# Chunked delta-rule attention: small triangular inverses moved from TensorE to VectorE by way of DRAM

**Trace summary.** The page is one execution under the profiler, slowest core; times in us unless marked ns, Lnnn a source line. Parts: engine busy times, 40 slices in busy tenths (PEclk is TensorE's granted clock), DMA queues, the critical chain, the costliest instruction groups (busy, mean ns, idle before and its releaser), DMA issues.

```text
span 2573.7 us, 42037 instructions
## 1 busy us (share of the span) xinstructions
PE 2501.1 (97%) x16476; PEld 2233.1 (87%) x16476; DVE 1185.0 (46%) x2237; ACT 873.6 (34%) x1898; POOL 429.8 (17%) x350
## 2 busy tenths in 40 slices
PE   6989889989999989999999999999999999999999
PEld 5888888878888869899999998999999998999998
DVE  5766557678777744443333333333333333333332
ACT  5857557756666631111111111111111111111111
POOL 7665547300000011000000000000000000000100
PEclk8989779989999989999999999999999999999999
DMA  1110101020000000000000000000000000000001
GB/s 65 38 44 22 43 23 37 2 86 13 0 0 0 0 25 25 25 1 25 25 1 25 25 1 26 11 15 26 1 25 26 1 25 26 1 25 25 1 13 62
DMA packets 13737, 55.26 MB, mean 21 GB/s; under 512 B 1408, under 2 KB 4608, under 8 KB 11648
## 3 DMA queue, kind: packets, MB, share of 16 engines
q10 hardware_dynamic: 6624, 37.10, 4.1%
q1 hardware_dynamic: 6944, 15.58, 1.9%
HBM read 47.95 MB, written 4.72 MB: 20 GB/s over the span
## 4 chain that ended last, share of the span: by engine, by line
PE 61%; issue 2%; DVE 0%; POOL 0%; DMA 0%; ACT 0%; SPq 0%; POOLq 0%; DVEq 0%
PE ex_y L51 30%; PE ex_h L51 30%; PE ex_logits L51 0%; DMA ex_fold<-fold 0%; POOL ex_w_lo L903 0%; POOL ex_col L917 0%; DVE ex_col L989 0%; DVE ex_r_lo L1038 0%; DVE ex_prob L986 0%; DVE ex_prob L998 0%; DVE ex_row L980 0%; DVE ex_row L984 0%; DVE ex_col L996 0%; DVE ex_acc L1019 0%; ACT ex_r_hi L952 0%
## 5 line engine op out<-in xcount | busy, mean ns | idle before, releaser
L952 ACT ACTIVATE ex_r_hi<-ex_h 128x512 fp32r<-128x512 f32 x384 | 229.0, 597 | 1250.0 <-PE ex_h L51 1250.0
L1038 DVE SCALAR_TENSOR_TENSOR ex_r_lo<-ex_h,ex_r_hi 128x512 fp32r<-128x512 f32 x384 | 265.4, 691 | 760.3 <-ACT ex_r_hi L952 759.7
L51 PE MATMUL ex_y<-ex_w_hi,ex_r_hi 128*128 128x384 f32 x1536 | 517.3, 337 | 0.9 <-DVE ex_r_lo L1038 0.9
L51 PE MATMUL ex_y<-ex_w_hi,ex_r_lo 128*128 128x384 f32 x1536 | 518.2, 337 | 0.0
L51 PE MATMUL ex_y<-ex_w_lo,ex_r_hi 128*128 128x384 f32 x1536 | 515.9, 336 | 0.0
L51 PE MATMUL ex_h<-x_hi,ex_w_lo 128*128 128x512 f32 x1152 | 456.3, 396 | 0.0
L51 PE MATMUL ex_h<-x_lo,ex_w_hi 128*128 128x512 f32 x1152 | 455.4, 395 | 0.0
L51 PE MATMUL ex_h<-x_hi,ex_w_hi 128*128 128x512 f32 x1152 | 449.1, 390 | 0.7 <-issue 0.4
L903 POOL TENSOR_TENSOR ex_w_lo<-ex_stage,ex_w_hi 128x512 fp32r<-128x512 f32 x96 | 123.7, 1290 | 1759.0 <-ACT ex_w_hi L937 1723.6
L1019 DVE SCALAR_TENSOR_TENSOR ex_acc<-ex_y,ex_prob,ex_acc 128x384 f32<-128x384 f32 x340 | 210.0, 618 | 279.8 <-PE ex_y L51 279.7
L51 PEld LDWEIGHTS ex_y<-ex_w_hi,ex_r_hi 128*128 128x128 f32 x1536 | 288.6, 188 | 18.8 <-DVE ex_r_lo L1038 1.4
(11 more groups left out here) (124 smaller groups left out, 3220.5 us busy)
## 6 DMA issues: line engine op xcount, KB each, us to landing
ex_stage<-w_exp ACTq DMA_DIRECT2D x15, 1536.0 KB, 6.3
at_qT<-q_t ACTq DMA_DIRECT2D x10, 512.0 KB, 4.1
out<-ex_acc SPq DMA_DIRECT2D x6, 768.0 KB, 3.5
at_v_in<-v ACTq DMA_DIRECT2D x11, 384.0 KB, 3.0
at_k_in<-k ACTq DMA_DIRECT2D x10, 384.0 KB, 4.8
de_stage<-w_in SPq DMA_DIRECT2D x8, 384.0 KB, 3.3
de_stage<-w_out SPq DMA_DIRECT2D x8, 384.0 KB, 3.2
ex_stage<-w_exp SPq DMA_DIRECT2D x2, 768.0 KB, 5.0
```

What stands on the lines that cost most here:

```text
L51: return nc.tensor.matmul(out, lhsT, rhs, start=start, stop=stop)
L952: nc.scalar.activation(r[tb % 2][0][:, j, :], h_bank[j][:], ACT.Relu).then_inc(hi_ready, 1)
L1038: nc.vector.scalar_tensor_tensor(out=r[tb % 2][1][:, j, :], in0=h_bank[j][:], scalar=0.0, in1=r[tb % 2][0][:, j, :].bitcast(F32), op0=ALU.max,
```

**Old kernel.**

| | before |
|---|---|
| median of 3 | 2574.84 us |
| span of the profiled execution | 2573.7 us |
| PE busy | 2501.1 us (97%), 16476 matmuls |
| DVE busy | 1185.0 us (46%), 2237 instructions |
| ACT busy | 873.6 us (34%), 1898 |
| POOL busy | 429.8 us (17%), 350 |
| DMA | 55.26 MB in 13737 packets, 1408 of them under 512 B |

**Reference program.**

```python
q, k, v: (4, 8, 768, 48); beta: (4, 8, 768)
k_n = k / (norm(k) + 1e-6)
state = 0
for t in range(768):
    y[t] = q[t] @ state
    v_old = k_n[t] @ state
    state = state + beta[t] * outer(k_n[t], v[t] - v_old)
x = y as (3072 tokens, 384 features)
h = x @ w_in;  g = h * tanh(softplus(h));  x = g @ w_out      # 384 -> 2048 -> 384
P = exp(x @ w_gate - max), rows and columns normalized 8 times
out = sum over 8 experts of P[:, e] * (relu(x @ w1[e]) @ w2[e])   # 384 -> 1024 -> 384
```

**Patch.** The blocks of 16 by 16 on the diagonal are no longer built by merge levels on TensorE. They are copied to DRAM (hop1) and read back with one block of one head per partition. VectorE inverts them there in four parts (base), they are stored into an image of T and Z in DRAM (hop2), and the image is loaded. TensorE merges three levels, T and Z in one step. Beta is applied where PSUM is evicted, instead of in a second scaled copy of the keys. The output leaves PSUM with tokens on partitions, and is then transposed. The halves of every second head's features are exchanged when v is loaded, and the rows of w_in are loaded in the matching order, by 17 transfers per piece. The loop over chunks is unrolled. The third number of an entry of the schedule tells for how many slots ahead the step works.

```diff
+LEVELS = [16, 32, 64]
...
 def attention_schedule():
...
+    merge = [(kind, i) for i in range(len(LEVELS)) for kind in ("X", "TZ")] + [("res", 0), ("corr", 0)]
     other = {
...
+        0: [("F1", 0, 1)],
+        1: [("F1", 1, 1)],
+        2: [("F2n", 0, 1)],
+        3: [("F2n", 1, 1)],
+        4: [("F2n", 2, 1)],
+        5: [("F2n", 3, 1), ("hop1", 0, 1)],
+        6: [("B2", 0, -1), ("RT", 0, 1), ("RT", 1, 1)],
+        7: [("B2", 1, -1)],
+        8: [("B3", 0, -1), ("RT", 2, 1), ("RT", 3, 1)],
+        9: [("B4", 0, -1), ("base", 0, 1)],
+        10: [("B3", 1, -1), ("B5", 0, -1), ("base", 1, 1)],
+        11: [("B4", 1, -1), ("base", 2, 1), ("square", 0, 2)],
+        12: [("B5", 1, -1), ("F2a", 0, 0), ("base", 3, 1), ("hop2", 0, 1), ("sum", 0, 2)],
+        13: [("F2a", 1, 0), ("root", 0, 2)],
+        14: [("F2a", 2, 0), ("B1", 0, 0), ("invert", 0, 2)],
+        15: [("F2a", 3, 0), ("B1", 1, 0), ("kn", 0, 2)],
...
+        def slots(merge, other):
+            for s in range(-AHEAD, NW + 1):
+                for name, i, ahead in SLOT:
+                    if 0 <= s + ahead < NW:
+                        if name == "M":
+                            merge(*i, s)
+                        else:
+                            other(name, i, s + ahead)
...
+            def load_v(s):
...
+                to, rows = pairs_of(v_in[s % W][:]), pairs_of(v[s // W, s % W])
+                sp.dma_start(to[:, :, 0, :], rows[:, :, 0, :]).then_inc(loaded_v[s % W], 16)
+                sp.dma_start(to[:, :, 1, D2:D], rows[:, :, 1, 0:D1]).then_inc(loaded_v[s % W], 16)
+                sp.dma_start(to[:, :, 1, 0:D2], rows[:, :, 1, D1:D]).then_inc(loaded_v[s % W], 16)
...
+            sp.wait_ge(tz_zero, 1)
+            for w in range(W):
+                sp.dma_start(hop_tz[w].rearrange("b r z h c -> (b r) z h c"), TZ[w][:]).then_inc(images_clear, 16)
...
+                if name == "hop1":
...
+                    sp.wait_ge(nAT_ready, G * (s + 1))
+                    for b in range(NB):
+                        sp.dma_start(hop_n[w][b].rearrange("h r c -> r h c"),
+                                     nAT[BS * b:BS * (b + 1), :, BS * b:BS * (b + 1)]).then_inc(hopped_n, 16)
+                    if s > 0:
+                        sp.wait_ge(base_done, s)
+                    sp.wait_ge(hopped_n, 16 * NB * (s + 1))
+                    sp.dma_start(base_in[:], hop_n[w].rearrange("b h r c -> (b h) (r c)")).then_inc(base_loaded, 16)
+                if name == "hop2":
...
+                    sp.wait_ge(base_cast, s + 1)
+                    if s < W:
+                        sp.wait_ge(images_clear, 16 * W)
+                    else:
+                        sp.wait_ge(tz_loaded[w], 16 * (s // W))
+                    for b in range(NB):
+                        for z in range(2):
+                            sp.dma_start(hop_tz[w][b, :, z, :, BS * b:BS * (b + 1)].rearrange("r h c -> h r c"),
+                                         base_out[UH * b:UH * (b + 1), z]).then_inc(hopped_tz, 16)
...
+                    sp.wait_ge(hopped_tz, 32 * NB * (s + 1))
+                    sp.dma_start(TZ[w][:], hop_tz[w].rearrange("b r z h c -> (b r) z h c")).then_inc(tz_loaded[w], 16)
+                    if s > 0:
+                        load_q(s)
...
+            for w in range(W):
+                last = nc.gpsimd.memset(TZ[w][:], 0.0)
+            last.then_inc(tz_zero, 1)
...
+                    if s >= W:
+                        pool.wait_ge(M_filled[i], m_count(s - W, ("res", 0)))
+                    nc.gpsimd.tensor_tensor(of_group(NT[s % W], i), of_group(nAT, i), four(ident), ALU.add).then_inc(NT_ready, 1)
...
+                    nc.gpsimd.tensor_tensor(rest[:], of_group(nAT, i), of_group(NT[s % W], i), ALU.subtract).then_inc(rest_ready, 1)
+                    pool.wait_ge(rest_ready, per_group(s, i))
+                    if s >= W:
+                        pool.wait_ge(M_filled[i], m_count(s - W, ("res", 0)))
+                    nc.gpsimd.tensor_tensor(of_group(RT[s % W], i), rest[:], four(ident), ALU.subtract).then_inc(RT_ready, 1)
...
+                    if kind == "TZ":
+                        act.wait_ge(M_filled[g], m_count(s, step))
+                        nc.scalar.copy(new_halves(i, TZ[s % W], g),
+                                       M_bank[g][:].rearrange("p (z q c) -> p z q c", z=2, c=LEVELS[i])).then_inc(M_drained[g], 1)
...
+                    if kind == "res":
+                        act.wait_ge(M_filled[g], m_count(s, step))
+                        nc.scalar.copy(of_group(E, g), bank4(M_bank[g])).then_inc(M_drained[g], 1)
...
+                if name == "hop2":
+                    act.wait_ge(base_done, s + 1)
+                    if s > 0:
+                        act.wait_ge(hopped_tz, 32 * NB * s)
+                    t = base[:].rearrange("p (t j) -> p t j", t=BS)
+                    nc.scalar.copy(base_out[:, 0], t)
+                    nc.scalar.copy(base_out[:, 1], t.rearrange("p t j -> p j t")).then_inc(base_cast, 1)
...
+                    if kind == "X" and i < NL - 1:
+                        dve.wait_ge(M_filled[g], m_count(s, step))
+                        nc.vector.tensor_tensor(split_cols(of_group(X[i], g), i, 0), merged(i, M_bank[g]),
+                                                split_cols(four(merge_mask[:, i, :]), i, 0), ALU.mult).then_inc(M_drained[g], 1)
+                    if kind == "corr":
+                        dve.wait_ge(M_filled[g], m_count(s, step))
+                        nc.vector.scalar_tensor_tensor(out=of_group(inv, g), in0=of_group(TZ[s % W][:, 1], g), scalar=2.0,
+                                                       in1=bank4(M_bank[g]), op0=ALU.mult, op1=ALU.add).then_inc(M_drained[g], 1)
...
+                    nc.vector.tensor_copy(view(into, BS, [step]), view(whole, 1, [step])).then_inc(base_step, 1)
...
+                for q in range(pairs):
+                    skip = q * step[0]
+                    last = nc.vector.tensor_tensor(
+                        cube[:, q * n ** 3:(q + 1) * n ** 3].rearrange("p (t j r) -> p t j r", t=n, j=n),
+                        bass.AP(whole.tensor, whole.offset + skip + n, [whole.ap[0], [1, n], [0, n], [BS, n]]),
+                        bass.AP(into.tensor, into.offset + skip, [into.ap[0], [0, n], [1, n], [BS, n]]), ALU.mult)
+                last.then_inc(base_step, 1)
+                dve.wait_ge(base_step, done + at + 1)
+                nc.vector.tensor_reduce(square, cube.rearrange("p (x r) -> p x r", r=n), AX.X, ALU.add).then_inc(base_step, 1)
...
+                for q in range(pairs):
+                    skip = q * step[0]
+                    half = square[:, q * n * n:(q + 1) * n * n]
+                    last = nc.vector.tensor_tensor(
+                        cube[:, q * n ** 3:(q + 1) * n ** 3].rearrange("p (t j r) -> p t j r", t=n, j=n),
+                        bass.AP(into.tensor, into.offset + skip + n * (BS + 1), [into.ap[0], [BS, n], [0, n], [1, n]]),
+                        bass.AP(half.tensor, half.offset, [half.ap[0], [0, n], [1, n], [n, n]]), ALU.mult)
+                last.then_inc(base_step, 1)
...
+                for q in range(pairs):
+                    skip = q * step[0]
+                    last = nc.vector.tensor_reduce(
+                        bass.AP(into.tensor, into.offset + skip + n * BS, [into.ap[0], [BS, n], [1, n]]),
+                        cube[:, q * n ** 3:(q + 1) * n ** 3].rearrange("p (t j r) -> p t j r", t=n, j=n), AX.X, ALU.add)
+                last.then_inc(base_done if 2 * n == BS else base_step, 1)
...
+                        dve.wait_ge(O_filled[b], o_count(b, "F2n", i, s))
+                        for a in range(2):
+                            h = 4 * i + 2 * a + b
+                            last = nc.vector.scalar_tensor_tensor(
+                                out=nAT[:, h, :], in0=O_bank[b][:, a * P:(a + 1) * P], scalar=beta_of(s)[:, h:h + 1],
+                                in1=nupper, op0=ALU.mult, op1=ALU.mult)
+                            if a == 1:
+                                last.then_inc(O_drained[b], 1)
+                    dve.wait_ge(O_drained[1], o_count(1, "F2n", i, s))
+                    dve.sem_inc(nAT_ready, 1)
...
+                    dve.wait_ge(O_filled[2 + i], o_count(2 + i, "B2", i, s))
+                    u = cols8(O_bank[2 + i])
+                    by = beta_of(s)[:, H * i:H * i + H].unsqueeze(2)
+                    nc.vector.tensor_tensor(U[i][:], u, by.to_broadcast([P, H, D]), ALU.mult).then_inc(O_drained[2 + i], 1)
...
+                    if at == 0 and g == 0:
+                        if s == 0:
+                            pe.wait_ge(units_ready, 1)
+                        pe.wait_ge(tz_loaded[s % W], 16 * (s // W + 1))
+                    if at == 0:
+                        pe.wait_ge(NT_ready, per_group(s, g))
...
+                        if kind == "X":
```

(161 more changed lines are left out.)

503 lines of the change are left out of this document (238 added, 265 removed).

**Outcome.** New time over old: 1.0894, so slower.

The changed kernel takes 2805.86 us (median of 4, 2803.24 to 2812.72) against 2576.7 us (2573.01 to 2580.28) for the kernel before on the same runs: a ratio of 1.0894, 95% interval 1.0876 to 1.0911. It is 229 us slower, where 2608 us was forecast and 2710 was the upper end of the range.

The account below looks back on a forecast made before the run. TensorE at the full clock was taken to bound attention, the first 520 us. The terms were 2574.8 - 12 (slots) + 35 (first inverse, zeroing TZ) + 10 (dense weights) = 2608 us, range 2530 to 2710.

Parts of the forecast that it names:

- front matmuls: At the start of the added chain in each slot: front matmuls and their evictions, about 10 us by estimate.
- the chain: Added in each slot, must close before the next slot's first merge, which waits for TZ: 39 us, 42 with allowance.
- the inverse 6 us: VectorE inverse in each slot: some 25 dependent small operations and four near the size of those of 0.4 us.
- the twelve slots 12 us shorter: Attention slots: the matmul saving mostly turns into a wait; about 1 us a slot remains, 12 in all.
- both trips through DRAM: Each slot: eight stores, landing and load, together 9 us; later sixteen stores, 5.2 plus 3.2, and a load, about 5.
- allowance of 3 us for the short runs: In each slot's transfers: 3 us added for 6,144 runs of 64 and 32 bytes, making 39 us into 42.
- TensorE at the full clock: Attention, first 520 us: at the full clock TensorE is busy 57.9 of 60 us, so it bounds this stretch.
- 42.9 us a slot: Attention before the change: 42 transposes in 300 us, six a slot, give seven slots; TensorE alone would then need 34.4.
- price of 53 ns each: Each slot: 160 of 352 fp16 matmuls removed at about 53 ns (40.6 us over 767), so 8.5 us.
- eight matmuls fewer and eight more: TensorE in each slot: eight fewer transposes and eight more narrow matmuls about cancel.
- forecast 35: Outside the slots: first inverse has nothing to hide behind, GpSimd zeroes TZ before the first square; about +35 us.
- forecast of 10: Dense stage's start: first weights need 17 transfers of 0.33 us instead of one, twice; about +10 us.

Follow-up runs that it names:

- run 16: Not a follow-up run: "run" is a verb here, for narrow matmuls that come 16 in a row instead of 8; no time belongs to it.

**Why the forecast of 2608 us was wrong, and what made the kernel slower.**

**The main cause is the loop from one slot's T and Z to the next slot's, which the change adds, together with the place of the inverse in VectorE's program.** The twelve slots took 160 us more, and in the middle of attention one took 58.5 us. The front matmuls, the store of the blocks, the inverse on VectorE, the store of its result and the load of T and Z have to follow one another inside a slot, and TensorE waits for the end. The largest part of the loss lies in one piece of it. With the four parts of the inverse put together and ahead of the other slot's work on VectorE, and nothing else changed, the kernel took 2693 us instead of 2806. The stretch from the loading of the blocks to the first store of the inverses shrank by 11.7 us and the slot by 11.8, and TensorE's wait for T and Z fell from 23.2 us in 240 to 2.1. That is 113 of the 229 us.

With constant T and Z, so that the merges wait for no result, and the inverse left where it was, the kernel took 2725 us, 81 less. With both changes it took 2669. Counted from 2725, the early inverse is thus worth 56 us even where nothing waits for it: it also stood in the way of other work, and how was not tested.

**The forecast saw the chain and mis-sized one term of it.** It added up the chain from T and Z to the next T and Z, gave the inverse 6 us and no wait in it, and arrived at 42 us a slot. Measured in one slot were 22.3 us: 8.0 us from the landing of the blocks until VectorE reached them in its program, and 14.3 us for the four parts. The inverse's own instructions were 8.4 of the 14.3; between them stood one state update and two outputs (x_lo), and the first output waited 4.0 us for ScalarE. The forecast priced the instructions and not the queue that they stand in, and it priced them low: in one piece, in the reordered kernel, they took 9.8 us. The front matmuls took 13.0 us instead of 10. The forecast had the twelve slots 12 us shorter and they were 160 longer: 172 of the 198 us that it missed by. The other 26 lie outside the slots.

**The price of the transfers was right, in part by luck.** Forecast were 22.4 us for both trips through DRAM and an allowance of 3 us for the short runs. Measured were 8.5 + 14.1 = 22.6 us. Two errors cancel in it: sixteen stores were issued in 7.9 us where 5.2 was forecast, and a store of 256 runs of 32 bytes landed in 1.7 us where 3.2 was. The Trainium skill, DMA: Bandwidth & Descriptors, Specifications, puts the smallest transfer for line rate at 512 B. The runs here lie below that, and with 8 KB a store the landing shows no cost from it; whether the longer issue comes from the short runs was not tested. The Trainium skill, DMA: Bandwidth & Descriptors, Anatomy of one DMA — SWDGE (gpsimd) path, gives about 2.0 us as the fixed cost of one DMA on GpSimd's path. The small ones here, on SyncE's, landed in 1.7 to 2.0 in the median.

**TensorE at the full clock was assumed, and it ran at 0.63.** The forecast showed a stretch at clock 1.00 and took its 42.9 us a slot, and from it 34.4 after the change, from another one, in which the kernel before has slots of two kinds: 36.5 us at clock 1.00 and 53 to 54 us at 0.72 to 0.74, with the same matmuls in each. A slot at the full clock was never 42.9 us long; that figure lies near the mean of the two kinds. The long ones, with about 6 us of idle time and then some 20 us at 0.50, are as many as the turns of the chunk loop, which the change unrolls. The forecast gave the unrolling no term, and no run isolated it.

In the changed kernel TensorE was busy 182 of 240 us at 0.63, and 16 narrow matmuls took 3.54 us at a granted 0.50 and 1.91 us at 1.00. What this costs depends on what else waits. With unused wide fp16 matmuls put between the narrow ones the clock rose to 0.82 and the time fell by 18 us, which fits TensorE's work being part of the loop. With the early inverse they raised the clock from 0.64 to 0.86 and the time did not change (2693 to 2699 us): once TensorE is quicker, the loop sets the slot. Without them TensorE's work at half clock is about as long as the loop, for with the merges waiting for nothing a slot still took 45.8 us instead of 46.7. Only when the merges waited for no result did the higher clock help, by 35 us, from 2669 to 2634 us, although TensorE did 32 matmuls a slot more. So the clock is a second cause, of at least 35 us where no loop holds the slot, and it lies hidden behind the first. The Trainium skill, TensorE: Matmul & The Clock Gate, Part 1, says that "the default state is throttled, and activity releases the throttle"; the runs agree in that matmuls added between the narrow ones raised the granted clock. It was at 0.50 also where the trace shows TensorE busy 4.00 of 4.00 us, on narrow fp32 matmuls (304 to 308 us).

**Where the low clock comes from is settled in part.** It isn't the idle gap at the start of the slot: with twelve matmuls put in there the clock was 0.65 and the time 2814 us. It isn't the smaller number of merge matmuls: the kernel before with three levels left out kept 0.85. Fillers between the narrow matmuls raise it, so these stretches have a part in it. The narrow matmuls now run 16 in a row instead of 8, but that alone is not what it takes: the kernel before, with 8 in a row, was at 0.50 from 182 to 202 us, with TensorE busy 20.00 of 20.00 us. There, from 115 to 500 us, only three slots had such a stretch, each after the idle time where the loop turns. In the changed kernel every slot from 127 to 593 us had a mean of 0.59 to 0.65. Narrow matmuls in a row and waits elsewhere in the slot come together in both kernels and were not told apart.

**The saving was real and smaller.** The kernel before without its three small levels took 2503 us, 71 us less, for 144 matmuls a slot. The forecast's price of 53 ns each gives 92. It was read where a part ran at half clock: between slots at the full clock the step is from 36.5 to 31.7 us, 33 ns each. In the changed kernel none of it is seen behind the longer slot. The forecast also took eight matmuls fewer and eight more for equal; the traces have eight transposes fewer and sixteen narrow matmuls more a slot (384 instead of 192 in all for the state update), which is small beside the rest.

**Outside the slots.** The first merge started 41 us later (forecast 35). The dense stage's 136 transfers of w_in in place of 8, 17 for each piece, cost 30.5 us against a forecast of 10. The forecast charged only the first two pieces, and the trace shows the issues going on for 87 us against 57, with TensorE busy 57 of 66 us from 761 to 827. Both are read from the traces; no run isolated them. Together they are 71 us, and the slots are the rest, 160.

**ScalarE's evictions were not it.** TensorE stood 5 us a slot behind them, a large entry in the list of waits. With the cast that blocked them moved to VectorE half of that wait went, the time was 2811 us, unchanged, and the wait for T and Z was longer instead.

**What to carry to other kernels.**

When work moves to an engine that also serves other slots, price its place in that engine's program: when its input lands, which instruction stands before it and what that one waits for. A chain that leaves an engine and must come back within one period is to be added up all the way round, and if it is longer than the work it hides behind, a saving in that work is not seen. Giving such a chain a second period was not tried here. Before trusting a price of a matmul read at clock 1.00, look whether the changed mix still gets that clock, and look at single slots: a mean of 42 us hid slots of 36.5 and 54.

**What the runs showed of the hardware that was not expected.**

Adding 32 unused fp16 matmuls of 512 columns a slot made a kernel faster, 2669 to 2634 us, by raising the granted clock from 0.67 to 0.91. A VectorE copy of 8 elements a partition, the first step of the inverse, took 0.18 us (median) in the changed kernel and 1.13 us in the one with the early inverse. In the instance traced, GpSimd ran a tensor operation beside the long one (270.00 to 271.27 us) and none beside the short one; whether that is the reason was not tested. A slot of the kernel before with 556 matmuls took 36.5 us at a granted clock of 1.00, and one with 557 took 54.4 us at 0.72, where TensorE was busy 47.8 us instead of 35.3. SyncE needed 0.30 to 1.7 us, 0.45 in the median, to issue one store of 256 short runs, and 0.34 us for a load of 1 MB.
